# Two feed-forwards behind an attention: pairs of feature products, then pairs of projections

**Trace summary.** One profiled execution on the slowest core, in us unless ns is written; L12 is line 12 of the kernel. 1 busy time (PEld: TensorE's weight loads), 2 busy tenths in 40 slices (PEclk: granted clock), 3 DMA queues, 4 the chain that ended last, 5 costly groups with the idle time before them and its releaser, 6 DMA issues.

```text
span 1004.5 us, 14354 instructions
## 1 busy us (share of the span) xinstructions
PE 990.7 (99%) x4925; PEld 821.7 (82%) x4925; DVE 538.4 (54%) x767; ACT 528.7 (53%) x894; POOL 132.1 (13%) x150
## 2 busy tenths in 40 slices
PE   8999999999999999999999999999999999999998
PEld 7899898888878888788888888888888888888886
DVE  8999986667767777678777322222222222222222
ACT  5667778778888888888877222212211112221112
POOL 2223326000000000045555300000000000000000
PEclk9999999999999999999999999999999999999999
DMA  7667631000000000011111100000100000000001
GB/s 242 191 196 210 206 111 56 9 1 1 1 1 0 0 0 0 0 32 48 48 49 48 38 1 1 1 1 21 42 0 0 0 0 31 32 0 1 1 0 63
DMA packets 36492, 42.27 MB, mean 42 GB/s; under 512 B 2912, under 2 KB 24928, under 8 KB 36448
## 3 DMA queue, kind: packets, MB, share of 16 engines
q1 hardware_dynamic: 36304, 41.43, 13.5%
q10 hardware_dynamic: 144, 0.26, 0.1%
HBM read 36.96 MB, written 4.72 MB: 41 GB/s over the span
## 4 chain that ended last, share of the span: by engine, by line
PE 89%; DVE 6%; issue 3%; ACT 1%; DVEq 0%; POOL 0%; ACTq 0%; POOLq 0%
PE banks L914 28%; PE banks L916 28%; PE banks L915 27%; PE banks L945 2%; DVE suffix L709 2%; DVE prefix L726 2%; PE banks L960 2%; DVE probs L743 1%; PE banks L965 1%; PE banks L935 1%; PE banks L975 0%; PE banks L950 0%; PE banks L985 0%; DVE state L757 0%; ACT qt L512 0%
## 5 line engine op out<-in xcount | busy, mean ns | idle before, releaser
L914 PE MATMUL banks<-xhi,whi 128*128 (+1 forms) x720 | 284.6, 395 | 0.0
L916 PE MATMUL banks<-xhi,wlo 128*128 (+1 forms) x720 | 283.1, 393 | 0.0
L915 PE MATMUL banks<-xlo,whi 128*128 (+1 forms) x720 | 280.5, 390 | 0.0
L874 DVE TENSOR_TENSOR prod<-prod,banks 128x512 f32<-128x512 f32 x72 | 49.5, 688 | 288.6 <-PE banks L916 288.6
L914 PE MATMUL banks<-ghi,whi 128*128 128x512 f32 x504 | 199.4, 396 | 1.6 <-DVE xraw L858 1.3
L916 PE MATMUL banks<-ghi,wlo 128*128 128x512 f32 x504 | 197.7, 392 | 0.0
L915 PE MATMUL banks<-glo,whi 128*128 128x512 f32 x504 | 196.3, 390 | 0.0
L916 PEld LDWEIGHTS banks<-xhi,wlo 128*128 128x128 f32 x720 | 135.1, 188 | 32.3
L915 PEld LDWEIGHTS banks<-xlo,whi 128*128 128x128 f32 x720 | 135.3, 188 | 30.9
L914 PEld LDWEIGHTS banks<-xhi,whi 128*128 128x128 f32 x720 | 135.1, 188 | 28.6
L600 ACT ACTIVATE prod<-banks 128x512 f32<-128x512 f32 x72 | 43.3, 601 | 185.5 <-PE banks L916 184.7
(11 more groups left out here) (77 smaller groups left out, 971.8 us busy)
## 6 DMA issues: line engine op xcount, KB each, us to landing
xb<-f_dram SPq DMA_DIRECT2D x24, 256.0 KB, 3.1
kb<-k_dram SPq DMA_DIRECT2D x24, 256.0 KB, 3.3
qb<-q_dram SPq DMA_DIRECT2D x24, 256.0 KB, 3.5
raw<-w_out_dram SPq DMA_DIRECT2D x28, 192.0 KB, 2.4
vb<-v_dram SPq DMA_DIRECT2D x24, 192.0 KB, 2.4
out_dram<-rows_out SPq DMA_DIRECT2D x13, 256.0 KB, 2.2
raw<-w_in_dram SPq DMA_DIRECT2D x16, 192.0 KB, 2.6
raw<-w_gate_dram SPq DMA_DIRECT2D x12, 192.0 KB, 2.5
```

What stands on the lines that cost most here:

```text
L874: dve.tensor_tensor(prod[:, i % NPROD], prod[:, i % NPROD], h_ps[1][:, :], ALU.mult).then_inc(p_done, 1)
L914: pe.matmul(ps, hi, xh, start=first, stop=False)
L915: pe.matmul(ps, hi, xl, start=False, stop=False)
L916: return pe.matmul(ps, lo, xh, start=False, stop=last)
```

**Old kernel.**

| | before |
|---|---|
| median of 3 runs | 1005.47 us (1005.47 to 1006.69) |
| profiled execution | 1006.7 us, span 1004.5 us |
| TensorE matmuls busy | 990.7 us, 4925 of them |
| VectorE busy | 538.4 us |
| ScalarE busy | 528.7 us |
| mean granted TensorE clock | 0.999 |

**Task.**

```python
def _moe_ref(x, w_in, w_out):          # 3072 x 384, d_ff 2048
    h = x @ w_in
    sp = np.where(h > 20.0, h, np.log1p(np.exp(np.minimum(h, 20.0))))
    g = h * np.tanh(sp)
    return (g @ w_out).astype(np.float32)

def _moe2_ref(x, w_gate, w_val, w_out):  # d_ff 1536
    gate = 1.0 / (1.0 + np.exp(-(x @ w_gate)))
    val = x @ w_val
    return (gate * val @ w_out).astype(np.float32)

def reference(**kwargs):
    ...
    x = np.ascontiguousarray(attn_out.transpose(0, 2, 1, 3)).reshape(B * S, H * D)
    x = _moe_ref(x=x, **moe_kwargs)
    return _moe2_ref(x=x, **moe2_kwargs)
```

**Change tried.** TensorE's step does nothing at an even position and works for two units at an odd one: two groups of feature products, then two projections. At the seam between the feed-forwards both products of the first unit of the second now stand together, ahead of the last two projections of the first, and ScalarE waits for the projection that still reads the buffer. In the second feed-forward the projection of a pair's second unit comes with the next pair, so ScalarE copies the output rows one step later.

```diff
@@ ScalarE
                     act.wait_ge(g_ready, NPASS * N1)
                     sigmoid(0, 0)
+                    act.wait_ge(acc_done, NPASS * N1 - 1)
                     product_high(0, 0)
...
-                if (at := back(p, i, 2, N2, NPASS)) and at[1] >= N2 - TP:
+                if (at := back(p, i, 3, N2, NPASS)) and at[1] >= N2 - TP:
...
-            run(act, NPASS, N2, PEELED, 2, glu)
+            run(act, NPASS, N2, PEELED, 3, glu)
@@ TensorE
-            def gate_val(p, i, products=range(2)):
+            def gate_val(p, i):
...
-                for m in products:
+                for m in range(2):
...
-                    pe.wait_ge(silu_done, NPASS * N1 - 1)
-                    gate_val(0, 0, (0,))
-                for lag, do in ((0, hidden), (LOOK, project)):
-                    if isinstance(p, int) and (p, i) == (0, 2) and lag == 0:
+                    pe.wait_ge(silu_done, NPASS * N1)
+                    gate_val(0, 0)
+                if i % 2 == 0:
+                    return
+                for lag, do in ((1, hidden), (0, hidden), (LOOK + 1, project), (LOOK, project)):
+                    if isinstance(p, int) and (p, i) == (0, 3) and do is hidden and lag == 1:
                         continue
                     if at := lag_b(p, i, lag):
                         do(*at)
-                if isinstance(p, int) and (p, i) == (NPASS, 0):
-                    pe.wait_ge(silu_done, NPASS * N1)
-                    gate_val(0, 0, (1,))
 
             def mlp2(p, i):
-                if isinstance(p, int) and (p, i) == (0, 0):
+                if i % 2 == 0:
                     return
-                for lag, do in ((0, gate_val), (1, project2)):
+                for lag, do in ((1, gate_val), (0, gate_val), (2, project2), (1, project2)):
+                    if do is gate_val and lag == 1 and isinstance(p, int) and (p, i) == (0, 1):
+                        continue
                     if at := back(p, i, lag, N2, NPASS):
                         do(*at)
 
-            run(pe, NPASS, POS1, LOOK + TP, LOOK, mlp1, 2)
-            run(pe, NPASS, N2, 1 + TP, 1, mlp2)
+            run(pe, NPASS, POS1, LOOK + TP, LOOK, mlp1, 3)
+            run(pe, NPASS, N2, 2 * TP, 2, mlp2)
```

**Predicted.** TensorE was taken to bound the kernel, busy 990.7 us. From 1005.5 us, 0.2 for a wait gave 1005.3, and a little allowed for matmul distances gave 1005.0 us, range 1001.5 to 1006.8.

**Outcome.** New time over old: 0.9968, so close to no change.

The changed kernel takes 1002.99 us (median of 8 runs, 1001.98 to 1004.53) against 1006.07 us for the kernel before, run beside it. The ratio is 0.9968, 95% interval 0.9959 to 0.9976: faster by 0.32%, about 3.1 us. The profiled execution took 1002.34 us, its span 1000.2 us against 1004.5; it is one of the faster ones of its kernel, and that of before (1006.7 us) the slowest of its own. The instruction counts are the same; the granted clock is 1.000 against 0.999.

A forecast was written before the change was run, and what follows sets the result against it.

The forecast's parts named there:

- no change: Whole kernel: time within 0.2% of the kernel before, chance 0.70, against 0.22 for faster and 0.08 for slower.
- the room it left for distances: Matmul distances, whole kernel: a little allowed for them takes the sum from 1005.3 to 1005.0 us.
- the company of VectorE and ScalarE: Matmuls around projections: 0.231 against 0.226 us read as those engines' unchanged work alongside, costing the same in another order.
- the term that the forecast put at next to nothing: Distance between TensorE's matmuls: said to cost the same after reordering, with only a little allowed.
- its strongest rival: Feature/projection switches: each slows matmuls behind, 0.06 us a unit, 10 us over 168; half gone, about 1000 us; faster 0.22.
- the two waits for row copies: Line 858, at a change of pass: both waits, 1.3 us together, should stay.
- the 0.2 us wait before the last projection: Last projection: its 0.2 us wait goes, as one more projection (9 matmuls, 2.1 us) stands ahead.
- No new wait should come: TensorE's pairs: no added wait; bank return has 2.1 us for a 0.69 us product, Mish 7.3 under 8.3 us.
- The slack of banks and buffers: Pairs: feature banks' slack unchanged; second value product needs the first one's bank after one gate product, 2.1 us.

**Why the prediction was wrong on the direction and right on the range.**

**The main cause.** In the kernel before, a projection leaves the feature matmuls behind it slow: nine of them take 2.09 us in place of 2.04. Pairing halves the number of places where features follow a projection. It gives a part back, as the first projection behind settled features takes 2.08 us and not 2.06. With pairs, two units of the second feed-forward go from 12.42 to 12.35 us and two of the first from 8.29 to 8.27 us, at most 3.7 us in all, and a wait at the end gives 0.4 more. With both projections reading the features (`xhi`, `xlo`) in place of their own data (`ghi`, `glo`), the kernel before took 995.58 us and the changed one 995.69, so that pairing brought nothing.

**What lies behind it.** Matmuls settle at 0.227 us where moving data and weights begin at the same offset, and at more where they do not. The features begin at the offset of the weight tile `whi` within 2048 bytes, `ghi` 576 beyond it: a projection on `whi` stays at 0.229 us a matmul. With `ghi` and all tiles behind the features moved to the common offset, the kernel before, its order untouched, took 995.04 us (ratio 0.9884), every group at 2.04 us. That the weights have a part in it shows at the end of each pass, where they come from spare tiles (`whi2`, `wlo2`) at the offset of `ghi`. In the changed kernel 36 feature matmuls on them take 8.40 us, 0.233 each, and the second projection behind them takes 2.04 us, the fast distance. With projections reading the features too, so that no switch of moving data was left, the eight groups of a pass on these spare weights still took 2.10 us and the others 2.04, but for a few matmuls right behind such a group. No run moved the weights alone.

**The forecast.** It was 1005.0 us, within 0.2% of the kernel before, with a range of 1001.5 to 1006.8 us and a chance of 0.22 for faster. Measured were 1002.99 us and a ratio of 0.9968 (0.9959 to 0.9976): within the range, but faster where no change was the likeliest case. The range held by the room it left for distances and not by the account behind it.

**The step that failed.** The prediction saw in the trace that matmuls around a projection are 0.231 us apart and later ones 0.226, and read that as the company of VectorE and ScalarE, "so it comes back in another order and costs the same". The runs deny this. With the same work on both engines, and the projections reading the features, the slow matmuls were gone wherever the weights came from `whi`, and the kernel took 995.58 us. So the distances were not a fixed cost that any order pays; the term that the forecast put at next to nothing measured about 3 us. The trace of before could have told: the nine feature matmuls behind a projection take 2.09 us in the first feed-forward as in the second, although ScalarE does five operations a unit in one and two in the other.

**The way that was named for faster.** The prediction named as its strongest rival that each switch between feature products and projections slows the matmuls behind it. That is what pairing made use of, but the rival's 1000 us was too low. It put 0.06 us on each unit of both stages, 10 us, and let half of it go. The total is near what the common offset gained (11.2 us), but a part of it is no switch: the projections themselves are slow, in any order. In the first feed-forward a feature group of nine never got beyond the slow matmuls, so pairing gains only in the second group of each pair, and part of it goes back as the first projection behind settled features is slower: 0.02 to 0.03 us a pair, 1.2 us over 48 pairs. The second gave 0.07 us a pair, 2.5 us over 36. Each stage paired alone took 1004.72 and 1003.95 us against 1006.15, 1.4 and 2.2 us less. The estimate also came from a change of pass, where one projection reads the spare weights. More switches cost time: with each projection of the second stage cut in two parts around the value product, the kernel took 1008.07 us, 1.9 us more.

**The waits.** That the two waits for row copies stay was right: 1.3 us in two, before and after. That the 0.2 us wait before the last projection goes was right as well; counted in the distance between matmuls it was worth 0.4 us. "No new wait should come" missed a small one of 0.2 us at the start of the first feed-forward. The slack of banks and buffers held in pairs everywhere else.

**The distance of matmuls at full clock.** TensorE: Matmul & The Clock Gate, in the Trainium skill, gives in its section "Wait — 56ns, not 53.3ns?" 215.7 ns from start to start for back-to-back matmuls of 512 columns once warm. Here the best distance is 227 ns (2.04 us for nine), with a weight load for each matmul and a granted clock of 1.00, so full speed, 2.4 GHz; the measurement decides. The slow groups add 1 to 3% to that.

**What to carry to other kernels.**

When TensorE never waits, its time is still not fixed: compare the distances between the starts of equal matmuls, group by group, before calling a reorder neutral, and take them from several units in a regular stretch. If the groups differ, look where their moving operands and their weights begin. Here placing all of them at one offset within 2048 bytes gave 1.2%, and reordering to switch less often 0.3%, a part of the same cost. Look at the odd stretches too: the end of a pass, where the weights lay elsewhere, told more than the regular stretch did.

**What the runs showed of the hardware that was not expected.**

- Equal fp32r matmuls (128x128 by 512 columns, one weight load each) settle at 0.227, 0.229 or about 0.233 us, by the places of their moving data and weights. At the same offset they run at 0.227 us, for two offsets of the moving data (features on `whi`, `ghi` on `whi2`). With the moving data 576 bytes on within 2048 they run at 0.229 us (`ghi` on `whi`), the other way round at 0.233 (features on `whi2`).
- The slowness outlives its cause: behind a projection the next ten feature matmuls are slow (nine take 2.09 us), although they read the same features as the fast ones behind them.
- Moving the projection's buffers by 64 bytes changed which group is slow (projection 2.08 to 2.10 us, gate product 2.09 to 2.06) and not the total. Moving them by 24576 bytes, twelve times 2048, changed nothing (ratio 1.0001). Placing them and the spare weights at the features' offset within 2048 bytes removed all of it (ratio 0.9884). Zeros as the projection's data changed nothing (ratio 1.0000).
- SBUF — State Buffer, in the Trainium skill, says under "Operand start alignment" that an operand must start at a multiple of its element size, and adds: "This is about legality, not speed". All placements here keep that rule, and their times differ by 11 us.
